# Slots, logits and scores placed together at a step's end, the drain reordered, and unused products on constants in TensorE's waits

### What is the reference?

```python
# attention: 4 batches, 8 heads, 768 rows, head size 64; 32 queries see 8 memory keys and 56 of their neighbourhood
a = softmax(scale * q_c @ k_full.T);  out = a @ v_full          # -> x: 3072 x 512
# middle layer
h = x @ w_in                                                     # 512 -> 2048
g = (a0 + a1*h + a2*h2 + a3*h3) / (1 + |b0|*|h| + |b1|*h2 + 1e-6)
x = g @ w_out                                                    # 2048 -> 512
# experts
logits = x @ phi                                                 # 3072 x 32 slots
d = softmax(logits, axis=0);  slot_input = d.T @ x               # over all tokens
slot_out[e] = relu(slot_input[e] @ w1[e]) @ w2[e]                # 8 experts, 512 -> 1024 -> 512
c = softmax(logits, axis=1);  result = c @ slot_out
```

### What was edited?

In a step, the scores of the next tile and the logits of an older one leave the place behind the first hidden block. The step now ends with the slots, then logits, then scores, of one tile further on than before. The transpose of the exponentials takes all 128 rows of `dT` instead of 32. In the drain, logits and `add_quadrants` of the last tile come earlier, and VectorE takes an accumulation and a running maximum in another order. `scl` and `tsum` get two columns in turn, so that the exponentials of a tile need not wait for the accumulation before. `spin` puts 128x128 float32 products on tensors at hand (`acc`, which holds zeros, or the constants) into banks that nobody reads at that moment. There are 28 of them before the first step and 20 from the drain on.

```diff
--- before.py
+++ after.py
@@ -77,8 +77,8 @@
         rs = sb("rs", [P, 2, HP])
         nm = sb("nm", [P, 2])
         ntm = sb("ntm", [P, 1])
-        scl = sb("scl", [P, 1])
-        tsum = sb("tsum", [P, 1])
+        scl = sb("scl", [P, 2])
+        tsum = sb("tsum", [P, 2])
         dsum = sb("dsum", [P, 1])
 
         w_raw = [x.rearrange("p (k n) -> p k n", n=512)
@@ -344,6 +344,16 @@
                 return mm(dst, src, ident[0:rows, 0:rows], start=True, stop=True, is_transpose=True)
 
 
+            def spin(count, bank, x):
+
+                for _ in range(count):
+                    mm(bank[:, 0:P], x[:, 0:P], x[:, P:2 * P], start=True, stop=True)
+
+            def spin_drain(b, t, count):
+
+                if b == B:
+                    spin(count, hb[:, 1, :], cst)
+
             def scores(b, t):
                 n = b * T + t
                 p = t % 2
@@ -441,7 +451,7 @@
                 n = b * T + t
                 pe.wait_ge(dT_done, n + 1)
                 pe.wait_ge(logit_kept, n + 1)
-                transpose(l_bank(n)[:, 2 * P + NS:2 * P + 2 * NS], dT[0:NS, :]).then_inc(dk_psum, 1)
+                transpose(l_bank(n)[:, 2 * P + NS:3 * P + NS], dT[:, :]).then_inc(dk_psum, 1)
 
 
             def slots(b, t):
@@ -482,16 +492,13 @@
                     if known and not 0 <= n + off < N:
                         return None
                     return bb, i % T
-                here, nxt, prev, prev2 = (tile(o) for o in (0, 1, -1, -2))
+                here, nxt, prev, prev2, nxt2 = (tile(o) for o in (0, 1, -1, -2, 2))
                 if here:
                     hidden(*here, 0)
-                if nxt:
-                    scores(*nxt)
                 if second:
                     wp_product(2)
-                if prev2 and not last:
-                    if known and n == 2:
-                        pe.wait_ge(wp_sb, 1)
+                if n == 2:
+                    pe.wait_ge(wp_sb, 1)
                     logits(*prev2)
                 if prev:
                     g_transposes(*prev, 0)
@@ -501,8 +508,11 @@
                     wp_product(3)
                 if prev:
                     g_transposes(*prev, 1)
-                if prev2:
+                if prev2 and not last:
                     add_quadrants(*prev2)
+                if drain:
+                    pe.wait_ge(h_read, FC * N)
+                    spin_drain(b, t, 1)
                 if nxt:
                     p_transposes(*nxt)
                 if here:
@@ -512,11 +522,13 @@
                 if prev:
                     g_transposes(*prev, 2)
                 if drain:
+                    spin_drain(b, t, 4)
                     g_transposes(*prev, 3)
+                    spin_drain(b, t, 3)
+                    logits(*prev)
                 if prev2:
                     d_transpose(*prev2)
-                if drain:
-                    logits(*prev)
+                    spin_drain(b, t, 1)
                 if here:
                     hidden(*here, 3, range(0, KD // 2))
                 if nxt:
@@ -530,14 +542,27 @@
                     wp_product(1)
                 if second:
                     wp_turns()
+                if drain:
+                    add_quadrants(*prev)
                 if prev2:
                     slots(*prev2)
-
+                if prev and 2 <= n < N:
+                    logits(*prev)
+                if nxt2:
+                    scores(*nxt2)
+
+            pe.wait_ge(consts_done, 2)
+            spin(10, sl, acc)
             pe.wait_ge(const_ready, 16)
             scores(0, 0)
+            spin(7, sl, acc)
             p_transposes(0, 0)
+            spin(3, sl, acc)
             attend(0, 0)
+            spin(5, sl, acc)
             x_transposes(0, 0)
+            scores(0, 1)
+            spin(3, sl, acc)
             for t in range(T):
                 step(0, t)
             for b in range(1, B - 1):
@@ -549,11 +574,13 @@
             step(B, 1)
 
 
+            spin_drain(B, 2, 3)
             pe.wait_ge(acc_done, N)
             for j in range(4):
                 i = transpose(gb[:, j * P:j * P + P], acc[:, j * P:j * P + P])
             i.then_inc(accT_psum, 1)
 
+            spin_drain(B, 2, 3)
             pe.wait_ge(accT_sb, 1)
             pe.wait_ge(wout_ready, 16 * FC)
             for f in range(FC):
@@ -561,10 +588,12 @@
                     i = mm(sl[NS * j:NS * j + NS, :], aT[:, j, NS * f:NS * f + NS], wout[:, 4 * f + j, :],
                            start=f == 0, stop=f == FC - 1)
                 i.then_inc(si_psum, 1)
+            spin_drain(B, 2, 3)
             pe.wait_ge(si_sb, 1)
             for kd in range(KD):
                 i = mm(mb[:, NS * kd:NS * kd + NS], sip[:, kd * P:kd * P + P], srep[:, 0:NS], start=True, stop=True)
             i.then_inc(siT_psum, 1)
+            spin_drain(B, 2, 1)
             pe.wait_ge(siT_sb, 1)
 
             def expert_hidden(grp, kd):
@@ -717,11 +746,18 @@
 
             def dispatch_exp(b, t):
                 n, p = b * T + t, t % 2
+
+                def scale():
+                    A(scl[:, p:p + 1], nm[:, 1 - p:2 - p], ACT.Exp, scale=-1.0, bias=nm[:, p:p + 1]).then_inc(scl_done, 1)
+
                 act.wait_ge(max_step, 2 * n + 2)
-                need(act, acc_done, n)
-                A(scl[:, :], nm[:, 1 - p:2 - p], ACT.Exp, scale=-1.0, bias=nm[:, p:p + 1]).then_inc(scl_done, 1)
+                need(act, acc_done, n - 1)
+                if n < N - 1:
+                    scale()
                 need(act, dk_psum, n)
-                A(dT[:, :], l_bank(n)[:, P:2 * P], ACT.Exp, bias=nm[:, p:p + 1], accum_out=tsum[:, :]).then_inc(dT_done, 1)
+                A(dT[:, :], l_bank(n)[:, P:2 * P], ACT.Exp, bias=nm[:, p:p + 1], accum_out=tsum[:, p:p + 1]).then_inc(dT_done, 1)
+                if n == N - 1:
+                    scale()
 
 
             def wp_row_copy():
@@ -745,16 +781,20 @@
                         return None
                     return b + i // T, i % T
                 here, nxt, prev, prev2 = (tile(o) for o in (0, 1, -1, -2))
+                if drain:
+                    part_copy(*prev2)
                 if prev:
                     inverse(FC * n - 1, 1)
                     inverse2(FC * n - 1, 1)
                 if known and n == 2:
                     wp_copy()
+                if prev2 and 2 < n < N:
+                    part_copy(*prev2)
                 if here:
                     hidden_reads(*here, 0)
                 if first:
                     w_high(3)
-                if prev2:
+                if prev2 and n in (2, N + 1):
                     part_copy(*prev2)
                 if prev:
                     gT_copy(*prev, 0)
@@ -926,14 +966,15 @@
 
 
             def accumulate(b, t):
-                n = b * T + t
+                n, p = b * T + t, t % 2
                 dve.wait_ge(dT_done, n + 1)
+                dve.wait_ge(scl_done, n + 1)
                 need(dve, sum_step, n)
-                V.scalar_tensor_tensor(out=dsum[:, :], in0=dsum[:, :], scalar=scl[:, 0:1], in1=tsum[:, :],
+                V.scalar_tensor_tensor(out=dsum[:, :], in0=dsum[:, :], scalar=scl[:, p:p + 1], in1=tsum[:, p:p + 1],
                                        op0=ALU.mult, op1=ALU.add).then_inc(sum_step, 1)
                 dve.wait_ge(slot_psum, n + 1)
                 need(dve, acc_done, n)
-                V.scalar_tensor_tensor(out=acc[:, :], in0=acc[:, :], scalar=scl[:, 0:1], in1=sl[:, :],
+                V.scalar_tensor_tensor(out=acc[:, :], in0=acc[:, :], scalar=scl[:, p:p + 1], in1=sl[:, :],
                                        op0=ALU.mult, op1=ALU.add).then_inc(acc_done, 1)
 
 
@@ -959,8 +1000,10 @@
                     w_low(3)
                 if here:
                     activation(*here, 0)
-                if prev2:
+                if prev2 and n <= N:
                     running_max(*prev2)
+                if n == N:
+                    accumulate(*tile(-3))
                 if here:
                     cubic(*here, 1)
                 if nxt:
@@ -969,13 +1012,15 @@
                     cubic(*here, 2)
                 if prev2:
                     d_copy(*prev2)
+                if n == N:
+                    running_max(*prev)
                 if nxt:
                     x_low(*nxt)
                 if here:
                     activation(*here, 1)
                     cubic(*here, 3)
                     activation(*here, 2)
-                if prev2:
+                if prev2 and n != N - 1:
                     accumulate(*prev2)
```

### What does the profiler show before the change?

The page is one execution under the profiler, slowest core; times in us unless marked ns, Lnnn a source line. Parts: engine busy times, 40 slices in busy tenths (PEclk is TensorE's granted clock), DMA queues, the critical chain, the costliest instruction groups (busy, mean ns, idle before and its releaser), DMA issues.

```text
span 544.1 us, 15702 instructions
## 1 busy us (share of the span) xinstructions
PE 511.5 (94%) x6508; PEld 373.2 (69%) x6508; DVE 444.9 (82%) x824; ACT 408.6 (75%) x775; POOL 0.2 (0%) x4
## 2 busy tenths in 40 slices
PE   2899999999999999999999999999999999679993
PEld 1657777877777777778777777777777777424552
DVE  5797898999899899999988999999899998451243
ACT  1777989888888888898888889888988898511122
POOL 0000000000000000000000000000000000000000
PEclk9999999999999999999999999999999999779997
DMA  8982462113302220321022112202220249989998
GB/s 345 428 328 96 160 252 98 38 64 99 98 19 83 99 92 8 100 98 74 27 100 98 35 66 99 100 5 96 99 91 10 80 156 339 412 331 367 408 412 360
DMA packets 23398, 85.29 MB, mean 157 GB/s; under 512 B 2592, under 2 KB 2720, under 8 KB 21408
## 3 DMA queue, kind: packets, MB, share of 16 engines
q1 hardware_dynamic: 23184, 84.09, 40.8%
q10 hardware_dynamic: 144, 0.20, 0.1%
HBM read 77.99 MB, written 6.29 MB: 155 GB/s over the span
## 4 chain that ended last, share of the span: by engine, by line
PE 89%; DVE 5%; ACT 2%; issue 1%; DMA 1%; DVEq 0%; SPq 0%; ACTq 0%
PE hb L405 17%; PE hb L407 16%; PE hb L406 16%; PE gb L344 9%; PE sl L452 4%; PE at L344 4%; PE mb L429 4%; PE at L382 3%; PE at L358 3%; PE hb L613 1%; PE at L575 1%; PE hb L575 1%; PE sl L561 1%; PE mb L344 1%; PE mb L437 1%
## 5 line engine op out<-in xcount | busy, mean ns | idle before, releaser
L405 PE MATMUL hb<-w_hi,x_hi 128*128 128x512 f32 x384 | 163.0, 424 | 1.5 <-DVE x_lo L886 1.5
L407 PE MATMUL hb<-w_hi,x_lo 128*128 128x512 f32 x384 | 152.1, 396 | 0.0
L406 PE MATMUL hb<-w_lo,x_hi 128*128 128x512 f32 x384 | 151.6, 395 | 0.0
L405 PEld LDWEIGHTS hb<-w_hi,x_hi 128*128 128x128 f32 x384 | 72.7, 189 | 33.0 <-issue 20.3
L407 PEld LDWEIGHTS hb<-w_hi,x_lo 128*128 128x128 f32 x384 | 72.4, 189 | 17.0
L895 DVE SCALAR_TENSOR_TENSOR qq<-h,bm,ab 128x512 f32<-128x512 f32 x96 | 71.8, 748 | 12.5 <-ACT h L694 12.5
L406 PEld LDWEIGHTS hb<-w_lo,x_hi 128*128 128x128 f32 x384 | 73.0, 190 | 12.1
L692 ACT ACTIVATE hs<-hb 128x512 f32<-128x512 f32 x96 | 56.5, 589 | 28.3 <-PE hb L407 28.2
L699 ACT ACTIVATE qq<-qq,cq 128x512 f32<-128x512 f32 x96 | 69.9, 728 | 10.4 <-DVE qq L895 10.3
L900 DVE SCALAR_TENSOR_TENSOR tt<-tt,cst,hs 128x512 f32<-128x512 f32 x96 | 72.1, 751 | 3.4
L910 DVE SCALAR_TENSOR_TENSOR g<-tt,cst,qq 128x512 f32<-128x512 f32 x96 | 71.5, 746 | 2.1
(11 more groups left out here) (152 smaller groups left out, 534.5 us busy)
## 6 DMA issues: line engine op xcount, KB each, us to landing
place<-w SPq DMA_DIRECT2D x60, 512.0 KB, 8.3
v_in<-v_windows SPq DMA_DIRECT2D x24, 520.0 KB, 5.5
kw<-k_windows SPq DMA_DIRECT2D x24, 512.0 KB, 4.6
qT<-q_t SPq DMA_DIRECT2D x24, 256.0 KB, 3.0
wout<-w_out_t SPq DMA_DIRECT2D x4, 1024.0 KB, 21.0
wout<-w_out SPq DMA_DIRECT2D x4, 1024.0 KB, 8.5
g<-w_in SPq DMA_DIRECT2D x3, 1024.0 KB, 9.2
out_dram<-o_c SPq DMA_DIRECT2D x6, 512.0 KB, 5.1
```

The source lines that it names most:

```text
L405: mm(o, x_hi[:, p, xs], w_hi[:, f, kd, :], start=kd == 0, stop=False)
L406: mm(o, x_hi[:, p, xs], w_lo[:, f, kd, :], start=False, stop=False)
L407: i = mm(o, x_lo[:, p, xs], w_hi[:, f, kd, :], start=False, stop=kd == KD - 1)
```

### What were the times without the change?

| | |
|---|---|
| median time | 548.36 us |
| profiled execution, its own time | 545.95 us |
| its span | 544.1 us |
| PE busy | 511.5 us, 94% |
| DVE busy | 444.9 us, 82% |
| ACT busy | 408.6 us, 75% |
| chain that ended last | PE 89%, DVE 5%, ACT 2%, issue 1%, DMA 1% |
| one step in the middle (from slots at 407.86 to slots at 426.47) | 18.61 us |
| DMA, whole span | 85.29 MB, mean 157 GB/s |

### What was expected?

TensorE was taken to set the main loop's pace, and the DMA engines' full rate to bound the expert weight loads. The terms 8 - 1 + 1.5 + 3 = 11.5 us gave 536.9 us, range 532.5 to 542 us.

### Faster or slower?

New time over old: 0.9728, so faster.

The changed kernel takes 532.49 us in the median of four runs, against 548.27 us before, where one of the four runs took 2702.29 us. The ratio, which leaves that run out and goes by the means of the others, is 0.9728 with a 95% interval of 0.9691 to 0.9765, so the kernel is faster by 14.9 us (12.9 to 16.9 us). The profiled execution took 532.43 us with a span of 530.6 us, against 545.95 us and 544.1 us before; the two traces differ by 13.5 us, since the profiled run of before was one of its quicker ones.

What follows compares the result with a forecast made beforehand.

Steps and rivals of the forecast that it cites:

- 8 us from 0.35 us a step: Main loop, 23 steps: joining the float32 groups saves about 0.15 us a step, the full transpose about 0.2 us.
- 1 us back: Last hidden product, which opens the weight loads: one more tile's logits stand ahead of it, costing 1 us.
- 1.5 us at the start from a faster TensorE: Start: unused products keep TensorE fast for scores, two sets of transposes and attend on the chain, worth about 1.5 us.
- 3 us from closed pauses in the weight loads: Expert weight loads behind the last hidden product: only gaps can be won, shares 0.49 and 0.45, together about 3 us.
- the drain gets 7 us shorter: Drain: perhaps 7 us shorter by pace and order, though the weight loads behind it limit what can be won.
- the two windows that the prediction names: Two pauses in the expert weight loads of the kernel before, with DMA shares of 0.49 and 0.45.
- The loss feared most: Main loop: the new order makes VectorE or ScalarE late by 0.5 us every step, giving 549 us or more.

Runs made afterwards that it cites:

- the old order: Kernel before with the full transpose and all 48 unused products, but its order of slots, logits, scores and drain kept: 541.21 us, ratio 0.9881.

### Why was the prediction right, and which of its terms were off?

**The main cause: fewer changes of the array's tile.** In the main loop TensorE is busy without a gap (380.00 of 380 us between 60 and 440 us, before and after), and a product whose tile (rows by columns of the array) differs from the one ahead of it costs about 0.13 us extra. Hidden products (x @ w_in) and full transposes use 128\*128, the running slot sums ("slots") and the logits 128\*32, scores and attend 64\*32, and the old 32-row transpose 32\*128. Counted through a step, four kernels lie nearly on one line:

| kernel | tile changes in a step | step |
|---|---|---|
| before | 9 | 18.62 us |
| before, with the full transpose alone | 7 | 18.37 us |
| changed, with the scores back behind the first hidden block | 6 | 18.23 us |
| changed | 5 | 18.09 us |

That is 0.125 us for each of the first two changes, and 0.14 us for each of the other two steps of the table. The change takes away four: two around the 32-row transpose, one between slots and logits (the same tile, now side by side), and one since scores and logits share one way in and out. With the full transpose alone the kernel took 541.94 us against 547.65 us, 6.2 us less by the ratio of 0.9886. With the scores put back the changed kernel was about 2.8 us slower. That slots and logits side by side save the remaining change was not built alone: it rests on the rows (slots hold TensorE for 0.88 us instead of 0.99 us) and on the table. Another explanation would be that the large operand of the hidden products loads slowly behind a small product; but logits hold TensorE for 0.99 us ahead of a hidden matmul and 0.99 us ahead of scores, so it is the change that is paid for. Over the 20 steps between the slots at 72.7 us and at 445.1 us (72.57 and 434.37 us after) the trace shows 10.6 us, of the 13.5 us between the two profiled runs.

The Trainium skill says in "TensorEngine Tiling (Array Packing)", Key Properties, that changing the tiling mode, not just the tile, drains TensorE. The traces agree that a change costs time, some 0.13 us each for the products here; that TensorE drains in it they do not show.

**The sum.** The forecast was 11.5 us in four terms, or 536.9 us; the traces show 13.5 us and the ratio 14.9 us. The measured median of 532.49 us is at the very edge of the stated range (532.5 to 542 us), so direction and main mechanism were right and the size was too small; the range held only just. In part two errors cancelled: the main loop brought 2.6 us more than forecast, the start 1.4 us less. And of the 4.5 us in the two terms that lean on the unused products (the start and the pauses), these products brought 1.2 us at most in the medians.

- *8 us from 0.35 us a step.* This is the term that was mis-sized. It is 0.53 us a step. The rows used were those of the transposes behind each group: 0.59 against 0.44 us behind logits, and 0.2 us for the 32-row transpose. The transpose gave 0.25 us. Putting slots, logits and scores together was counted as one switch saved, but it saves two, and they gave 0.28 us instead of 0.15 us. Left out were the way into a group (0.09 us), and that slots and logits have the same tile, so that a slots group ahead of logits takes 0.88 us instead of 0.99 us. Asking of every product "is the next one's tile the same?" would have found all four.
- *1 us back, because one more tile's logits stand ahead of the last tile's hidden product, whose first block opens the weight loads.* It was 0.9 us: from the last full step's slots to the end of that block are 4.04 us before (445.10 to 449.14) and 4.93 us after (434.37 to 439.30).
- *1.5 us at the start from a faster TensorE.* Wrong: the first slots of the changed kernel come 0.13 us earlier, and without its unused products they come no later (72.42 and 72.56 us, against 72.57 us with them). The products do run faster there (the first transposes 0.66 us instead of 1.12 us; four transposes take 0.44 us only behind a hidden block, and behind a wait 0.66 us at full clock, so the pace that could be won was smaller than it looked), but the time is not TensorE's. The chain goes through the second copy of w_in on ScalarE. It waits for its load until 17.48 us before and 17.71 us after, and the transposes of `xn` (the attention's result) in the first step come at 32.13 and 32.25 us. The prediction followed the chain of before without looking at what lay 0.2 us behind it.
- *3 us from closed pauses in the weight loads, though the drain gets 7 us shorter.* Right in kind: from the end of the last tile's first hidden block to the end of the span are 94.96 us before and 91.30 us after, 3.7 us less, with no pause left. The pauses before are worth 3.4 us of transfer time over four windows of 2 us; the two windows that the prediction names leave only 2.2 us, so its 3 us are more than these two show. The drain up to the first expert product got 5.7 us shorter (26.6 to 20.9 us). That the unused products were needed for this holds for some runs only, as told below.

Together: 0.13 + 10.6 - 0.9 + 3.7 = 13.5 us.

**The loss feared most**, VectorE or ScalarE late at every step, did not come. The step is 18.09 us without a single exception in the trace, and VectorE's busy share rises from 92% to 94% between 60 and 440 us (348.88 and 357.97 us of 380 us). The prediction's price for it was a little high: 0.5 us in each of 23 steps is 11.5 us, which cancels the gain (548.4 us) and does not turn it into a loss. Whether the second columns of `scl` and `tsum` are what kept VectorE and ScalarE in time was not tried.

**What the unused products and the new drain are worth.** Little in the median and something in the spread. Without the unused products the changed kernel took 532.83 and 533.39 us in the medians of two series of runs, but the first run of each took 537.8 and 538.7 us, with the clock at 0.50 in the drain (the level of 1.2 GHz) and the weight loads stopped; about 4 us of that were lost behind the last hidden matmul, and 1.4 and 2.3 us in the main loop at full clock, for which the traces give no cause. With them no run was over 533.7 us. The new order of the drain shortens the way to the first expert product from 22.9 to 20.9 us at an equal clock, and the end hardly moves: it comes 80.6 us after the last hidden matmul with the old order, and 80.5 and 79.9 us in two runs with the new one. So with the clock held up, the drain's order brought no more than those two runs differ by. Where the clock is left alone, the rest of the change seems to matter. Without the products the changed kernel had a mean clock of 0.989 to 0.997 in eight of eleven runs; the kernel before, on the same two chips, had 0.978 to 0.986 in all of its eighteen, and with the full transpose alone it had 0.979 to 0.985 in its four. Of the eight quick runs there is no trace, so which part of the new order does this stays open. Open too is why the first run of a series, which is also the profiled one, is the one with the lowest clock.

The Trainium skill says in "TensorE: Matmul & The Clock Gate", What's actually happening, that the throttled state is the default and activity releases it. The drain agrees: idle waits of 0.69 to 1.58 us between products go with a granted clock of 0.50 to 0.83 before, and filling them with products keeps it at 1.00.

### What carries over to other kernels?

When TensorE is the limit, list the products of a step with the tile of each (the pair in the timeline's rows) and order them so that equal tiles stand together; each change saved here was worth 0.13 us, and a small product may be cheaper when it is padded to its neighbours' tile. Look for what is due just behind the chain before you pay for a faster stage: at the start it was a load 0.2 us away, at the end a queue of weight loads that only its pauses could shorten. Products that only keep the clock up belong where a low clock delays such a queue: here the median moved by 1.2 us at most, while the slowest run took 533.7 us with them and 538.7 us without. Judge them by single runs and their clocks, not by the median alone.

### What did the runs show of the hardware that was not expected?

- A transpose of 128 rows costs less than one of 32 rows between full-size products: 1.95 us against 2.21 us for the stretch around it, and 6.2 us in the kernel's time by its ratio.
- The granted clock's row reads 1.00 from 5 to 15 us in the kernel before, while four transposes take 1.12 us there and 0.66 us later in the same trace. At the start of a trace the durations tell the pace, and the clock's row does not.
- With the early products the clock can dip afterwards: it was 0.73 from 30 to 35 us in the kernel with the old order, and 0.66 from 25 to 30 us in the one with the scores put back. In the first the last hidden matmul was 2.1 us late; in the second the transposes of `xn` were not (31.85 us). The changed kernel has the same early products, and its clock did not dip in either of its traces.
- Without the unused products the mean granted clock of one and the same kernel was 0.975 in both profiled first runs and 0.984 to 0.997 in the nine that followed, and the time was about 5 us longer with it.
